# Strassen's seven products in 8 of 9 token blocks of a chain of two MLPs

**Profile.** How to read it: one execution, slowest core, us unless ns; L and a number is a source line. 1 busy time by engine, 2 the same in 40 slices (tenths; PEclk the granted TensorE clock), 3 DMA queues, 4 the chain that set the end, 5 groups by cost and what they waited for, 6 DMA issues and landing times.

```text
span 1513.6 us, 20967 instructions
## 1 busy us (share of the span) xinstructions
PE 1500.2 (99%) x8688; PEld 1222.6 (81%) x8688; DVE 753.4 (50%) x1232; ACT 622.7 (41%) x982; POOL 0.7 (0%) x7
## 2 busy tenths in 40 slices
PE   7999999999999999999999999999999999999999
PEld 5778888888888888888888888888888888888887
DVE  6677666766667666676666664222121221212121
ACT  5655554555546455454655443222121222212121
POOL 0000000000000000000000000000000000000000
PEclk9999999999999999999999999999999999999999
DMA  8611210111101111011110212010010101101000
GB/s 299 230 63 64 85 35 29 63 42 57 36 29 63 43 55 37 29 64 42 50 43 8 90 50 84 1 56 30 26 56 1 56 2 55 56 0 57 1 28 28
DMA packets 37615, 81.04 MB, mean 54 GB/s; under 512 B 3216, under 2 KB 3216, under 8 KB 37520
## 3 DMA queue, kind: packets, MB, share of 16 engines
q1 hardware_dynamic: 36368, 77.61, 15.3%
q10 hardware_dynamic: 1152, 2.10, 0.4%
HBM read 58.72 MB, written 20.97 MB: 53 GB/s over the span
## 4 chain that ended last, share of the span: by engine, by line
PE 98%; DVE 1%; ACT 0%; DMA 0%; issue 0%; SPq 0%; DVEq 0%
PE banks L313 32%; PE banks L315 31%; PE banks L314 31%; PE banks L375 1%; PE banks L348 1%; PE banks L359 1%; DMA raw<-w_out 0%; DVE weights L730 0%; DVE hidden_parts L730 0%; ACT L568 0%; ACT hidden_parts L517 0%; DVE stats L752 0%; ACT weights L517 0%; DVE exponentials L757 0%; ACT r_buf L568 0%
## 5 line engine op out<-in xcount | busy, mean ns | idle before, releaser
L313 PE MATMUL banks<-x_parts,weights 128*128 128x512 f32 x1152 | 458.3, 398 | 0.0
L315 PE MATMUL banks<-x_parts,weights 128*128 128x512 f32 x1152 | 449.4, 390 | 0.0
L314 PE MATMUL banks<-x_parts,weights 128*128 128x512 f32 x1152 | 448.9, 390 | 0.0
L313 PE MATMUL banks<-hidden_parts,weights 128*128 128x512 f32 x864 | 337.1, 390 | 0.1
L315 PE MATMUL banks<-hidden_parts,weights 128*128 128x512 f32 x864 | 336.3, 389 | 0.0
L314 PE MATMUL banks<-hidden_parts,weights 128*128 128x512 f32 x864 | 336.2, 389 | 0.0
L861 DVE TENSOR_TENSOR g_buf<-turns,banks 128x512 f32<-128x512 f32 x72 | 49.5, 688 | 422.6 <-ACT turns L683 422.6
L313 PEld LDWEIGHTS banks<-x_parts,weights 128*128 128x128 f32 x1152 | 216.2, 188 | 47.7 <-DVE g_buf L828 0.7
L315 PEld LDWEIGHTS banks<-x_parts,weights 128*128 128x128 f32 x1152 | 216.2, 188 | 46.2
L314 PEld LDWEIGHTS banks<-x_parts,weights 128*128 128x128 f32 x1152 | 216.4, 188 | 42.6
L730 DVE TENSOR_TENSOR hidden_parts<-g_buf,hidden_parts 128x512 fp32r<-128x512 f32 x216 | 149.6, 693 | 138.6 <-ACT hidden_parts L517 138.0
(11 more groups left out here) (48 smaller groups left out, 740.2 us busy)
## 6 DMA issues: line engine op xcount, KB each, us to landing
kq_buf<-kq SPq DMA_DIRECT2D x34, 512.0 KB, 3.6
x_spill<-out_st SPq DMA_DIRECT2D x36, 256.0 KB, 2.5
x_raw<-x_spill SPq DMA_DIRECT2D x9, 1024.0 KB, 5.0
outT<-out_st SPq DMA_DIRECT2D x36, 256.0 KB, 2.3
v_buf<-vT SPq DMA_DIRECT2D x34, 256.0 KB, 2.7
raw<-w SPq DMA_DIRECT2D x16, 512.0 KB, 4.3
raw<-w_out SPq DMA_DIRECT2D x12, 512.0 KB, 5.4
raw<-w_in SPq DMA_DIRECT2D x8, 512.0 KB, 5.1
```

The lines of the kernel that those rows point to most:

```text
L313: nc.tensor.matmul(out, w_h, x_h, start=first, stop=False)
L314: nc.tensor.matmul(out, w_h, x_l, start=False, stop=False)
L315: return nc.tensor.matmul(out, w_l, x_h, start=False, stop=last)
```

**Timings so far.**

| | before |
|---|---|
| time, median of 3 runs | 1514.35 us (1512.82 to 1514.62) |
| time of the profiled execution, its span | 1515.42 us, 1513.6 us |
| TensorE (PE) busy | 1500.2 us, 99% |
| VectorE (DVE) busy | 753.4 us, 50% |
| ScalarE (ACT) busy | 622.7 us, 41% |
| bytes moved by DMA | 81.04 MB, mean 54 GB/s |
| granted TensorE clock | 1.00 |
| chain that ended last | PE 98%, DVE 1% |

**Task.**

```python
# q, k, v: (8, 8, 576, 64); attention inside chunks of 64 tokens
scores = scale * np.matmul(q_c, k_c.transpose(0, 1, 2, 4, 3))
scores = scores - np.max(scores, axis=-1, keepdims=True)
attn = np.exp(scores)
attn = attn / (np.sum(attn, axis=-1, keepdims=True) + 1e-09)
x = np.matmul(attn, v_c)           # as (4608 tokens, 512)
h = x @ w_in                       # 512 -> 2048
g = h * np.cos(h)
x = g @ w_out                      # 2048 -> 512
a = x @ w1                         # 512 -> 1024
b = x @ w2
h = a * b @ w3                     # 1024 -> 1024
y = h @ w_out2                     # 1024 -> 512
```

**Modification.** Tokens 512 to 4607 form four superblocks of 1024 tokens. In each of the four matrix products of a superblock, the operands are cut in two by two quadrants and the product is made as seven products of combined quadrants. The weight combinations are made once, while block 0 is computed in the ordinary way: for each of 28 items the four raw quadrants are loaded (512 KB), four sums are formed on VectorE, all eight are split in a high part on ScalarE and a low part on VectorE, and the seven that are used are stored to DRAM (1792 KB). A superblock then streams 196 slots of 256 KB from there through a ring of 16 in SBUF; each slot serves six matmuls. The stages 1 and 3 (into the hidden width) go item by item, seven slots each; the stages 2 and 4 (back to 512) go by phases, one product after another. ScalarE copies partial sums from PSUM to SBUF (snapshots), VectorE adds them to other banks, and the activations' own combinations are made on VectorE. All activations stay in SBUF, the spill of x2 to DRAM is gone, and the angle is reduced in one pass in place of two. The kernel runs superblock by superblock through both MLPs.

The core of the diff (lines starting with - and blank lines are left out):

```diff
+SBS = 4
+ITEMS = 28
...
+PRODUCT = (1, 5, 4, 6, 2, 3, 7)
+PHASES = (1, 2, 4, 6, 5, 7, 3)
+FACTOR = {1: 0, 2: 1, 3: 2, 5: 3, 6: 4, 7: 5, 4: 6}
+SLOTS, RING = 196, 16
+STAGE_AT = {1: 0, 2: 56, 3: 112, 4: 168}
...
+def factor_of(n):
+    m = n % SLOTS
+    if m < 56:
+        return m // 7, FACTOR[PRODUCT[m % 7]]
+    if m < 112:
+        return 8 + (m - 56) % 8, FACTOR[PHASES[(m - 56) // 8]]
+    if m < 168:
+        return 16 + (m - 112) // 7, FACTOR[PRODUCT[(m - 112) % 7]]
+    return 24 + (m - 168) % 4, FACTOR[PHASES[(m - 168) // 4]]
...
+    comb = nc.dram_tensor("combinations", (ITEMS, P, 7, 2, 256), F32, kind="Internal").ap()
...
+        XP = at("x_parts", [P, 8, 2, 2, 512], F32R)
...
+        ring = at("ring", [P, RING, 2, 256], F32R)
...
+        G = at("hidden", [P, 8, 4, 512], F32)
...
+        SN = at("snapshots", [P, 8, TB], F32)
+        TF = at("angles", [P, 2, 1024], F32)
...
+            def load_raw(n):
+                if n >= 2:
+                    sp.wait_ge(o_lo, n - 1)
+                if n == 24:
+                    for i in range(4):
+                        sp.wait_ge(fold_stored[i], 64)
+                src = raw_w[n] if n < 24 else fold_spill[n - 24]
+                sp.dma_start(raw_b[:, n % 2, 0:4, :], src).then_inc(raw_landed[n % 2], 16)
+            def store_item(n):
+                sp.wait_ge(o_lo, n + 1)
...
+            def load_slot(n):
+                item, f = factor_of(n)
+                if n >= RING:
+                    sp.wait_ge(slot_done, n - RING + 1)
+                if n < SLOTS:
+                    sp.wait_ge(o_stored[o_buffer(item)], stores(o_buffer(item), item))
+                sp.dma_start(ring32[:, n % RING], comb[item][:, f]).then_inc(ring_landed[n % RING], 16)
...
+            def parts(out, w, x, first, last, resumes=False):
...
+                nc.tensor.matmul(out, w_h, x_h, start=first, stop=False, skip_group_check=resumes)
+                nc.tensor.matmul(out, w_h, x_l, start=False, stop=False, skip_group_check=resumes)
+                return nc.tensor.matmul(out, w_l, x_h, start=False, stop=last, skip_group_check=resumes)
...
+            for i in range(8):
+                pe.wait_ge(o_lo, i + 1)
+                if i >= 2:
+                    pe.wait_ge(g0_done, i - 1)
+                for nh in range(2):
+                    for k in range(4):
+                        if i == 0 and nh == 0:
+                            pe.wait_ge(x0_lo, k + 1)
+                        m = parts(pair0(i)[:, nh, :], item0(i, k // 2, nh, k % 2 * P),
+                                  [XP[:, k // 2, h, k % 2, :] for h in range(2)], k == 0, k == 3)
+                m.then_inc(o_used, 1)
...
+            def item_slot(s, stage, i, pos, bank, first):
+                n = slot_by_item(s, stage, i, pos)
+                pe.wait_ge(ring_landed[n % RING], 16 * (n // RING + 1))
+                if i == 0:
+                    pe.wait_ge(xp_lo, xp_los(s, stage, pos))
+                for k in range(2):
+                    m = parts(PS[:, bank, :], [ring[:, n % RING, h, k * P:(k + 1) * P] for h in range(2)],
+                              [XP[:, pos, h, k, :] for h in range(2)], first and k == 0, k == 1, not first)
+                m.then_inc(slot_done, 1)
...
+            def items(s, stage):
+                attention = stage == 3 and s < SBS
+                for i in range(8):
+                    x = i % 2
+                    if i >= 2:
+                        pe.wait_ge(add_done, adds(s, stage, i - 2, 22))
+                    elif stage == 3:
+                        pe.wait_ge(add_done, adds(s, 2, 0, 21))
+                    elif s > 1:
+                        pe.wait_ge(add_done, adds(s - 1, 4, 0, 21))
+                    else:
+                        pe.wait_ge(u0_done, 8)
+                    item_slot(s, stage, i, 0, x, True)
+                    if attention and i > 0:
+                        attend(unit(s, i - 1))
+                    if i >= 1:
+                        pe.wait_ge(add_done, adds(s, stage, i - 1, 12))
+                    elif stage == 3:
+                        pe.wait_ge(add_done, adds(s, 2, 0, 22))
+                    elif s > 1:
+                        pe.wait_ge(add_done, adds(s - 1, 4, 0, 22))
+                    else:
+                        pe.wait_ge(y0_sb, 1)
+                    item_slot(s, stage, i, 1, 6, True)
+                    if i >= 1:
+                        pe.wait_ge(add_done, adds(s, stage, i - 1, 21))
+                    elif stage == 3:
+                        pe.wait_ge(add_done, adds(s, 2, 0, 12))
+                    elif s > 1:
+                        pe.wait_ge(add_done, adds(s - 1, 4, 0, 12))
+                    item_slot(s, stage, i, 2, 2, True)
+                    if attention:
+                        if i == 0:
+                            pe.wait_ge(add_done, adds(s, 2, 0, 11))
+                        scores(unit(s, i))
+                    pe.wait_ge(snap_done, snaps(s, stage, i, "P1"))
+                    item_slot(s, stage, i, 3, x, False)
+                    if i >= 1:
+                        pe.wait_ge(add_done, adds(s, stage, i - 1, 11))
+                    item_slot(s, stage, i, 4, 3, True)
+                    pe.wait_ge(snap_done, snaps(s, stage, i, "P5"))
+                    item_slot(s, stage, i, 5, 6, False)
+                    pe.wait_ge(snap_done, snaps(s, stage, i, "U2"))
+                    item_slot(s, stage, i, 6, x, False)
+                    if attention:
+                        transposes(unit(s, i))
...
+            def phase(s, stage, ph, bank, opens):
+                tiles = 8 if stage == 2 else 4
+                for i in range(tiles):
+                    n = slot_by_phase(s, stage, ph, i)
+                    k = (tiles * ph + i) // 2
+                    pe.wait_ge(ring_landed[n % RING], 16 * (n // RING + 1))
+                    if i % 2 == 0:
+                        pe.wait_ge(sp_lo, splits(s, stage, k))
+                    for d in range(2):
+                        m = parts(PS[:, bank + d, :], [ring[:, n % RING, h, d * P:(d + 1) * P] for h in range(2)],
+                                  [XP[:, split_buf(k), h, i % 2, :] for h in range(2)],
+                                  opens and i == 0, i == tiles - 1, not opens)
+                    m.then_inc(slot_done, 1)
+                    if stage == 4 and ph == 0 and i == 1 and s < SBS:
+                        attend(unit(s, 7))
...
+            def phases(s, stage):
+                pe.wait_ge(add_done, adds(s, stage - 1, 7, 12))
+                phase(s, stage, 0, 6, True)
+                if stage == 4 and s < SBS:
+                    pe.wait_ge(attn_sb, unit(s, 7) + 1)
+                elif stage == 2 and s == 1:
+                    pe.wait_ge(y0_sb, 2)
+                phase(s, stage, 1, 4, True)
+                pe.wait_ge(add_done, adds(s, stage - 1, 7, 22))
+                phase(s, stage, 2, 0, True)
+                pe.wait_ge(snap_done, snaps(s, stage, 0, "P1"))
+                phase(s, stage, 3, 6, False)
+                phase(s, stage, 4, 2, True)
+                pe.wait_ge(snap_done, snaps(s, stage, 0, "U2"))
+                phase(s, stage, 5, 6, False)
+                pe.wait_ge(snap_done, snaps(s, stage, 0, "P5"))
+                phase(s, stage, 6, 2, False)
...
+            for s in range(1, SBS + 1):
+                items(s, 1)
+                phases(s, 2)
+                items(s, 3)
+                phases(s, 4)
...
+            for n in range(2, ITEMS):
+                store_item(n)
+                if n + 2 < ITEMS:
+                    load_raw(n + 2)
...
+            def item_hi(n):
+                b, m = o_buffer(n), earlier(n)
+                act.wait_ge(o_sum, 4 * n + 4)
+                if m is not None:
+                    act.wait_ge(o_used, m + 1)
+                    act.wait_ge(o_stored[b], stores(b, m))
...
+                nc.scalar.copy(O[b][:, :, 0, :], raw_b[:, n % 2, :, :]).then_inc(o_hi, 1)
...
+            def snap_item(s, stage, i, which):
+                pos = {"P1": 0, "P5": 1, "U2": 3, "U3": 6}[which]
+                bank = 6 if which == "P5" else i % 2
+                act.wait_ge(slot_done, slot_by_item(s, stage, i, pos) + 1)
+                if i >= 2:
+                    act.wait_ge(add_done, adds(s, stage, i - 2, READER[which]))
+                elif stage == 3:
+                    act.wait_ge(add_done, adds(s, 2, 0, (11, 22)[which[0] == "U"] if i == 0 else
+                                               (21, 12)[which[0] == "U"]))
+                elif s > 1:
+                    act.wait_ge(y_stored[(11, 22)[which[0] == "U"] if i == 0 else (21, 12)[which[0] == "U"]],
+                                16 * (s - 1))
+                nc.scalar.copy(SN[:, SN_AT[i % 2][which], :], PS[:, bank, :]).then_inc(snap_done, 1)
...
+            def item_sums(n):
+                b12, b11, b21, b22, t1, t2, t3, t4 = [raw_b[:, n % 2, q, :] for q in range(8)]
```

(340 more changed lines are left out.)

1282 lines of the change are left out of this document (753 added, 529 removed).

**Estimate beforehand.** TensorE was taken to bound the kernel. Superblocks beginning near 385 us, plus 1112 us of their matmuls and attention, plus 50 us of waits, summed to 1547 us; predicted 1545 us, range 1450 to 1600 us.

**Effect.** The edit cost 2.3% of the run time.

The kernel after takes 1549.36 us (median of 4 runs, 1546.94 to 1551.99) against 1514.14 us for the kernel before on the same chip: ratio 1.0234, 95% interval 1.0214 to 1.0255. It is 2.3% slower, 35 us, although it runs 672 fewer of the 128x512 matmuls. The profiled execution took 1546.94 us, its span is 1545.1 us.

The account below looks back on a forecast made before the run.

Parts of the forecast that it names:

- The saving: TensorE, eight token blocks: seven products for eight remove 672 matmuls of 0.226 us, so 152 us leave the path.
- The period of an item: Block 0, preparing one item's weight combinations: 12.7 to 14 us per item, against 5.4 us of TensorE matmuls.
- the load's landing: Block 0, DMA: the raw load queues behind the 1792 KB store, so 2304 KB land 8.5 us after issue.
- the sums: Block 0, VectorE: forming an item's sums after its load lands takes about 1.9 us, an estimate scaled from a 0.69 us pass.
- the low parts: Block 0, VectorE: making an item's low parts takes 2.3 us, an estimate scaled from a 0.69 us pass.
- a gate: Block 0, first eight items: a gate adds 1.2 us to the period of an item.
- the 25 items: Block 0: from about 67 us, after the fold and two items, 25 more items take some 320 us, ending near 385 us.
- The other side: Block 0: load lands after its own 3.6 us, period about 8.5 us, kernel about 1440 us; chance of faster 0.31.
- The superblocks: Four superblocks: 1064 us of matmuls plus 48 us of attention make 1112 us, with 50 us added for waits.
- 24 attention units: Superblocks: attention stays, each unit 0.60 + 0.69 + 0.69 = 2.0 us, 48 us in all.
- 50 us for waits: Superblocks: 50 us added for VectorE only nearly keeping pace and for some 16 changes of stage.
- VectorE keeps pace: Superblocks' first stage: VectorE's load is about 9.0 us per item against 9.5 us of TensorE, so it nearly keeps pace.

**Why the prediction of 1545 us, slower, was right, and which of its terms were off.**

**The cause.** The kernel after is 35 us slower because of how the weight combinations are prepared during block 0. An item's raw quadrants have only two buffers, so the load of item n+2 can be issued only when VectorE has finished item n, at the same moment as item n's 1792 KB store. The 512 KB load then lands 7.6 us later and VectorE stands idle before it, 128.3 us in all. With two more raw buffers, and nothing else changed, that wait is gone and the kernel took 1421.2 us: 128 us less, and 6.1% faster than the kernel before. With the load merely issued ahead of the store it landed in 4.2 us, and the kernel took 1466.5 us.

**The saving.** The prediction took 672 matmuls at 0.226 us, 152 us, from the path. With the combined weights streamed through the ring of 16 slots TensorE's pace is 0.227 us, so the saving is there in full. Block 0 eats it: from the end of the fold (w3 @ w_out2, made at the start) to the first superblock pass 319.9 us, in which TensorE has 672 matmuls (152 us) and eight units of attention (17 us) to do. The other 151 us are idle time or slower clock.

**The period of an item.** The prediction added it up from the load's landing, the sums, the low parts and, in the first eight items, a gate: 14 us, and 12.7 after those. Measured were 12.8 us in the first eight, and 11.9 on average over the 25 items from 83.4 us to 380.6. Two terms were a little large, the landing 8.5 us against 7.6 measured and the sums 1.9 against 1.55; the low parts (2.28 measured) and the gate (1.22) hit. Against that, the 25 items began at 83.4 us and not at 67, since the cosine and the gate of TensorE's first item stand before the low parts of item 2. The period too long by some 20 us in all and the start too early by 16 us cancel by luck, and block 0 ended at 388.8 us where 385 was forecast.

**Why the load lands late.** The prediction laid it to the load's place behind the 1792 KB store on the same queue, and let all 2304 KB pass before it lands. That is what happened: the store's 128 packets moved from 96.1 to 101.8 us, and only then the load's. The size was a little off, 8.5 us for 7.6. What the queue explains is narrower than it looks, though, for another queue did not free the load. Issued from GpSimd's queue it landed in 8.3 us, its packets again behind all of the store's, and the kernel took 1558.1 us in one run; issued from ScalarE's hardware queue at the same moment as the store, it landed in 7.8 us, and the kernel took 1552.8 us in one run. The Trainium skill, DMA: Bandwidth & Descriptors, section "Issuing engines are not separate DMA queues", has all issuing engines share the same 16 DMA engines and their transfers interleave; the run from ScalarE's queue agrees where both were issued at once. Where the load was issued 1.4 us later on that queue, or 0.26 us later on GpSimd's, the packets did not mix but came one transfer after the other. Its section "Queues, rings and completion order" adds that an engine takes turns between queues, packet by packet. With both issued at once the run from ScalarE's queue agrees with that too: 16 packets of the store and 16 of the load moved in the same microsecond. A turn of the store is 14 KB and one of the load 4 KB, with 128 of each, so equal turns let the small transfer end no sooner than the large one. Turns equal in bytes would have landed it near 5.6 us, by an estimate from the 4.2 us of a load issued first and the 1.4 us that 512 KB more cost in the kernel before. Why the later of two transfers found no turn stays open, and whether a store in smaller packets would let the load pass was not tried.

**The other side.** The strongest way to a faster kernel was that the load doesn't queue behind the store but lands after its own 3.6 us, the kernel then at about 1440 us. The kernel as it stands did not go that way, but its price was about right: issued ahead of the store the load lands in 4.2 us, and the kernel took 1466.5 us.

**The superblocks.** Forecast were 1064 us of matmuls, 48 us for 24 attention units and 50 us for waits, 1162 us in all; measured are 1151.7 us, and 4.6 us behind the last matmul. The matmuls are worth 1066 us. A unit's three pieces move the large matmuls around them by 0.83, 0.45 and 0.83 us, 2.1 us against the 2.0 forecast from their lengths, so 24 units cost 51 us. That leaves 35 us of waits where 50 were put: the term of the sum that was mis-sized. In each of the three superblocks with attention 2 to 3 us go to waits at its first unit, mostly for the softmax on VectorE; 1.5 us stand at the end of each of them, for a sum on VectorE; and 3.8 us in each second stage. The first stage takes 77.0 us for 336 matmuls worth 76.1, so VectorE keeps pace as forecast. Streaming 206 MB of weights is not a cause of the loss: TensorE's pace on them is 0.227 us, and with the preparation mended the superblocks still take 1152 us.

**The balance.** The span grew by 31.5 us. The parts are -152 us (672 matmuls fewer), +151 (block 0 beyond its own matmuls and attention), +35 less the 7 that the kernel before has in waits of this kind, +3 (the fold ends at 68.9 us and not at 66.3) and +1 behind the last matmul: 31 us. The forecast of +31 us for a measured +35 is closer than its parts, of which some cancelled.

**What to carry to other kernels.**

When a change cuts work on the bounding engine and adds preparation elsewhere, write down the ring of waits that one prepared item goes round (issue, landing, passes, release, next issue) and compare its period with the bounding engine's work per item; here it was 12.8 against 5.4 us, and it decided the sign. The cures here were depth and order: two more buffers, in room that is idle at that time, gave back 128 us, and a small load issued ahead of a large store 83 us. Moving the load to another queue gave nothing, beside a store of as many packets, each 3.5 times as large. And what a small group of matmuls costs is read from the starts of the large ones around it, with waits kept apart.

**What was not expected of the hardware.**

- Two transfers issued together from two hardware queues did not let the small one finish early: 512 KB beside 1792 KB landed in 7.8 us, against 4.2 us when issued 0.37 us ahead on the same queue. The two queues moved the same number of packets (16 and 16 in one microsecond), of 14 KB in one and 4 KB in the other.
- A load issued a little after the store got no turn until the store's packets were through, on a queue of its own too: 0.26 us later on GpSimd's queue, its packets moved after 101.9 us and the store's from 96.4 to 101.9; 1.4 us later on ScalarE's queue, after 202.6 us and the store's from 197.1 to 202.6.
- TensorE's granted clock was 0.80 on average from 69 to 389 us, where it was busy for 222.9 of 320 us in bursts, a mean between the two levels, 1.2 and 2.4 GHz. In the kernel before it was 1.00 throughout, and with four buffers it was 0.97 to 1.00 from 60 to 240 us. Its busy time of 222.9 us there is 54 us more than its work is worth at full clock. The ring of waits in block 0 has no matmul in it, which speaks for a small cost in the kernel's time; no run changed the clock alone, so the cost isn't shown.
- Four buffers took the DMA to 398 GB/s over 60 us with stores and loads mixed, at 98% busy, more than the 201 GB/s of the superblocks' streaming.
